# Attention values stored in four copies and loaded by one transfer over 128 partitions

## The chip, the cores and the metric

The kernel runs on one core of a Trainium2 chip. The metric is the device time of one execution in microseconds (us). Three runs of the kernel before gave 944.61, 942.52 and 940.28 us; the median is 942.52 us. The execution that was profiled took 940.05 us.

The engines are named as the profile names them: PE is TensorE (PEld its weight loads), DVE is VectorE, ACT is ScalarE, POOL is GpSimd, SP is SyncE. An engine name with a q, as SPq, is that engine's instruction queue issuing something such as a DMA.

## The reference

All arithmetic is float32. Three stages follow one another.

```
# attention: batch 4, heads 8, sequence 576, head dimension 64
scores = q @ k.T / sqrt(64) + bias(head, i, j)     # bias: a small MLP over log distances
attn   = softmax(scores);  x = attn @ v            # x becomes 2304 rows of 512
# routed experts: 8 experts, each token goes to the one with the highest gate logit
h = relu(x @ w1[e]);  x = gate * (h @ w2[e])       # 512 -> 1024 -> 512
# three-way maximum layer
u = max(x @ w1, x @ w2, x @ w3);  out = u @ w_out  # 512 -> 768 -> 512
```

The inputs are laid out on the host before the launch (function `lay_out`); this is outside the measured time.

## The kernel before, in words

**Order of the work.** A first stage builds the bias table (L72 to L218) and writes it to DRAM. Then attention runs head by head. The four batches are taken as two pairs, so each head has two units, u = 0 and u = 1, and there are 16 units in all. In each unit PE makes score tiles (L635, L643) into PSUM; DVE adds the bias and takes the row maximum (L779); ACT takes the exponential and the row sum (L833); DVE transposes 32x32 blocks (L791) into pT; PE multiplies pT with the values (L679); ACT copies the result out (L847) and PE turns it (L695). Heads 1 to 7 run in a loop on PE. After attention come the routing, the experts and the last layer.

**The values.** The DVE transpose works inside 32-partition blocks, so the key index of pT lies on 32 partitions, once in each of four quadrants that hold different query rows. The product at L679 therefore needs the same 32 rows of values in each quadrant: the tile v_raw[u] is 128 partitions of 2304 numbers (9216 bytes), and partitions 32a to 32a+31 are copies of one another. There are two such tiles, one per unit parity. The input holds one copy, 32 rows, per pair and head. `load_values` (L396) issues four DMAs from the SP queue, one per quadrant, all reading the same 32 rows; each adds 16 to the semaphore v_in[u], and PE waits for 64 per head (L667, with VALUE_LOADS of L394) before the first value product of a unit.

**The SP queue.** SP issues nearly all loads of attention, in a fixed order (L493 to L521). Per head it is: five bias tiles for the coming head, each as soon as DVE has read the tile it overwrites (`bias_rows`, L460); keys and queries of the next head for u = 0 (`keys_queries`, L401); values for u = 0 as soon as PE has finished with the tile (`values_rows`, L489, which waits for o_filled); keys and queries for u = 1; a store of an earlier head's output (`store_rows`, L372); values for u = 1; another store. Heads 1 to 5 or so also carry a load of expert weights. An instruction that waits holds everything behind it on SP. All these transfers share one hardware queue (q1) and the core's 16 DMA engines.

Of the kernel before, what the change touches and what calls it, by code (L numbers as in the profile page):

```python
# [26 lines left out]
BATCH, HEADS, SEQ, DH = 4, 8, 576, 64  # L27
HIDDEN = 32
# [3 lines left out]
PAIRS = BATCH // 2  # L32
# [198 lines left out]
KEY_BLOCKS = SEQ // HIDDEN  # L231
QUADRANTS = P // HIDDEN


def lay_out(inputs):

    arrays = {name: np.ascontiguousarray(inputs[name]) for name in _INS}

    def by_dimension(a):
        return a.reshape(PAIRS, 2, HEADS, SEQ, DH).transpose(0, 2, 1, 4, 3)

    turned = by_dimension(arrays["q"])
    queries = np.zeros((PAIRS, HEADS, 2, DH, FULL * P + 2 * REM), np.float32)
    queries[..., :FULL * P] = turned[..., :FULL * P]
    for b in range(2):  # L250
        queries[:, :, b, :, FULL * P + b * REM:FULL * P + (b + 1) * REM] = turned[:, :, b, :, FULL * P:]
    arrays["q"] = queries.reshape(PAIRS, HEADS, P, FULL * P + 2 * REM)
    arrays["k"] = np.ascontiguousarray(by_dimension(arrays["k"])).reshape(PAIRS, HEADS, P, SEQ)
    gate = np.zeros((2, DH, HEADS, 3, EXPERTS), np.float32)
    for b in range(2):
        gate[b, :, :, b, :] = gate[b, :, :, 2, :] = arrays["moe_w_gate"].reshape(HEADS, DH, EXPERTS).transpose(1, 0, 2)
    arrays["moe_w_gate"] = gate.reshape(P, HEADS, 3 * EXPERTS)
    values = arrays["v"].reshape(PAIRS, 2, HEADS, KEY_BLOCKS, HIDDEN, DH).transpose(0, 2, 4, 1, 3, 5)
    arrays["v"] = np.ascontiguousarray(values).reshape(PAIRS, HEADS, HIDDEN, 2 * KEY_BLOCKS * DH)
    return arrays  # L260


def build_attention(nc, sem, q, k, v, w1, b1, w2, bias_flat, identity_dram, routing, x_dram, x_stored, x_tok, x_tok_at, stage, early_weights, near_done, w2_done, first_weights, w1_done, stage_in, w_gate):
# [4 lines left out]
    with ExitStack() as ctx:  # L268
        def sb(name, shape, dt=F32):
            return ctx.enter_context(nc.sbuf_tensor(name, shape, dt))  # L270
# [4 lines left out]
        def sems(name, n):  # L275
            return [sem(f"{name}{i}") for i in range(n)]
# [10 lines left out]
        v_raw = [sb(f"v_raw{u}", [P, 2, KEY_BLOCKS, DH]) for u in range(2)]  # L287
# [26 lines left out]
        q_in, k_in, v_in = sems("q_in", 2), sems("k_in", 2), sems("v_in", 2)  # L314
# [76 lines left out]
            pool.wait_ge(tok_bias_made, 4)  # L391
            nc.gpsimd.tensor_tensor(routing["logits"][:], bias_of[:, 0], bias_of[:, 1], ALU.add).then_inc(gate_added, 1)

        VALUE_LOADS = 16 * QUADRANTS  # L394

        def load_values(eng, it, u):  # L396
            rows = v[u, bass.ds(it, 1)].rearrange("a j x -> (a j) x")
            for a in range(QUADRANTS):
                eng.dma_start(v_raw[u][a * HIDDEN:(a + 1) * HIDDEN].rearrange("p b c d -> p (b c d)"), rows).then_inc(v_in[u], 16)

        def keys_queries(sp, it, u):  # L401
            if not (isinstance(it, int) and it == 0):
# [47 lines left out]
        def sync_part(sp, later_loads):  # L450
# [38 lines left out]
            def values_rows(it, u):  # L489
                sp.wait_ge(o_filled, unit(it - 1, u) + 1)  # L490
                load_values(sp, it, u)

            for u in range(2):  # L493
                load_values(sp, 0, u)
                keys_queries(sp, 1, u)
                if u == 0:
                    sp.dma_start(turn_gate[:, 0, GATE:TURNED], identity_dram).then_inc(turn_gate_in, 16)
# [119 lines left out]
        def tensor_part(pe):  # L617
# [44 lines left out]
            def values(it, u, blocks, turned_beside=True):  # L662

                n = unit(it, u)
                if blocks[0] == 0:
                    pe.wait_ge(turned, TILES * n + TILES)
                    pe.wait_ge(v_in[u], VALUE_LOADS * it + VALUE_LOADS)  # L667
                    if not (isinstance(n, int) and n == 0):
# [1235 lines left out]
def build_program(nc, a):  # L1904
# [5 lines left out]
    with ExitStack() as ctx:  # L1910
# [8 lines left out]
        def sem(name):  # L1919
# [22 lines left out]
        early_weights = [(rows, slots[:, slot_of(0), near:near + CHUNK], slots[:, slot_of(0), rest:rest + CHUNK])  # L1942
                         for rows, near, rest in first[HALF_LOADS:]]
        attention = build_attention(nc, sem, a['q'], a['k'], a['v'], a['w1'], a['b1'], a['w2'], bias_flat, ident_dram, inputs,
                        x_dram, x_stored, x_tok, x_tok_at, stage, early_weights, near_done, w2_done, first_weights, w1_done, stage_in, a['moe_w_gate'])
        far = nc.alloc_sbuf_tensor_at("far_weights", [P, KD * FF2], F32R, offset=x_tok_at + 4 * RING * CHUNK)
# [53 lines left out]
```

## Time and profile before

| what | value |
|---|---|
| median of three runs | 942.52 us |
| profiled execution | 940.05 us |
| its span | 938.3 us |
| PE busy | 883.4 us (94%) |
| DVE busy | 535.4 us (57%) |
| ACT busy | 341.8 us (36%) |
| value loads | 64 DMAs of 288 KB, median 5.5 us to landing |
| all DMA traffic | 121.13 MB |

The span is the time from the first to the last instruction of the profiled execution; the profiled time is 1.75 us more. Busy shares are averages over stages that have different limits, so a change to attention is read from the stretch of attention (about 56 to 300 us of the span), not from the whole. In the queries by window, the DMA share is the mean busy share of the 16 DMA engines, where 1.0 is all of them; it can read a little over 1.0 because packets overlap.

### The profile page before, as it was taken

How to read it: one execution, taken by the hardware profiler on the slowest of the kernel's cores; microseconds unless marked ns; L12 is line 12 of the kernel's file. 1: busy time of each engine (PE TensorE's matmuls, PEld its weight loads, DVE VectorE, ACT ScalarE, POOL GpSimd, SP SyncE). 2: the span in 40 equal slices, each digit the busy share in tenths (PEclk: the TensorE clock that was granted, in tenths of full speed). 3: DMA queues.
4: the chain of work that ended last, by engine and by line, in shares of the span. 5: the costliest groups of instructions: out<-in, count | busy, mean ns of one | idle time of the engine just before them, and what ended most of it. 6: DMA issues, size and time to landing. Idle time of an engine off the chain costs nothing.

```text
span 938.3 us, 24929 instructions
## 1 busy us (share of the span) xinstructions
PE 883.4 (94%) x9803; PEld 759.1 (81%) x9803; DVE 535.4 (57%) x1008; ACT 341.8 (36%) x750; POOL 329.4 (35%) x347
## 2 busy tenths in 40 slices
PE   6877899998998799999999999999999999999998
PEld 3456677777776588888888888889999999999997
DVE  7987889999995754444444764454424242323231
ACT  6975677787775233220002321242010101111000
POOL 0235545543431698540004662676210202010100
PEclk9978999999999899999999999999999999999999
DMA  4789688888775886530003551562110102000001
GB/s 156 268 237 250 182 202 228 219 228 227 183 179 188 286 270 208 168 112 24 23 23 101 160 189 48 161 194 104 57 45 12 57 1 68 1 34 1 34 1 34
DMA packets 70715, 121.13 MB, mean 129 GB/s; under 512 B 26648, under 2 KB 29992, under 8 KB 68600
## 3 DMA queue, kind: packets, MB, share of 16 engines
q1 hardware_dynamic: 46440, 74.04, 27.2%
q10 hardware_dynamic: 18784, 30.56, 10.9%
q0 software_dynamic: 5424, 15.58, 5.1%
q8 instruction: 49, 0.80, 0.4%
q14 instruction: 18, 0.15, 0.0%
HBM read 93.25 MB, written 26.90 MB: 128 GB/s over the span
## 4 chain that ended last, share of the span: by engine, by line
PE 73%; DVE 11%; issue 7%; POOL 3%; ACT 2%; DMA 1%; DVEq 1%; ACTq 0%; POOLq 0%
PE moe_banks L1577 24%; PE moe_banks L1498 14%; PE moe_banks L1532 13%; PE moe_banks L1594 8%; PE o_ps L679 5%; DVE hid L153 4%; DVE pT L791 3%; PE s_ps L643 3%; DVE probs L779 2%; PE moe_banks L1516 2%; POOL slots L1306 2%; PE moe_banks L1480 1%; DMA x_behind<-x_rows_by_tile,source 1%; ACT x_tok L874 1%; PE s_ps L635 1%
## 5 line engine op out<-in xcount | busy, mean ns | idle before, releaser
L1306 POOL TENSOR_TENSOR slots<-x_tok,slots 128x512 fp32r<-128x512 f32 (+1 forms) x116 | 140.8, 1253 | 152.7 <-ACT slots L1397 152.5
L1577 PE MATMUL moe_banks<-yT,slots 128*128 128x384 f32 x1080 | 193.1, 334 | 0.0
L1577 PEld LDWEIGHTS moe_banks<-yT,slots 128*128 128x128 f32 x1080 | 187.9, 188 | 0.5
L1397 ACT CAST slots<-x_tok 128x512 fp32r<-128x512 f32 (+1 forms) x116 | 67.7, 602 | 239.6 <-PE moe_banks L1498 124.2
L1498 PE MATMUL moe_banks<-slots,xT 128*128 x600 | 145.6, 399 | 0.6 <-issue 0.6
L1532 PE MATMUL moe_banks<-slots,hT 128*128 x600 | 140.4, 390 | 1.1 <-POOL slots L1306 0.6
L1532 PEld LDWEIGHTS moe_banks<-slots,hT 128*128 128x128 f32 x600 | 112.5, 188 | 25.0 <-issue 1.7
L1498 PEld LDWEIGHTS moe_banks<-slots,xT 128*128 128x128 f32 x600 | 112.4, 191 | 24.1 <-issue 1.0
L833 ACT ACTIVATE probs<-probs,negmax 128x576 f32<-128x576 f32 x144 | 111.1, 772 | 57.1 <-DVE negmax L779 55.9
L779 DVE CUSTOM_DVE_ANT_0 probs<-s_ps,bias 128x576 f32<-128x576 f32 x144 | 103.5, 752 | 23.0 <-PE s_ps L643 15.6
L679 PE MATMUL o_ps<-pT,v_raw 32*64 32x160 f32 (+1 forms) x4608 | 98.0, 295 | 13.2 <-issue 6.2
L791 DVE STREAM_TRANSPOSE pT<-probs 128x576 f32<-128x576 f32 x144 | 104.0, 757 | 0.0
L679 PEld LDWEIGHTS o_ps<-pT,v_raw 32*64 32x64 f32 x4608 | 79.1, 131 | 25.3 <-issue 23.7
L1830 DVE TENSOR_TENSOR best<-best,moe_banks 128x384 f32<-128x384 f32 x36 | 19.9, 554 | 132.0 <-PE moe_banks L1577 128.0
L1350 POOL DMA_INDIRECT out<-o,out_row_of x15 | 14.7, 982 | 198.7 <-ACT o L1435 198.7
L643 PE MATMUL s_ps<-kT,qT 64*128 64x288 f32 x720 | 65.8, 316 | 13.7 <-DVE negmax L779 12.1
L536 POOL TENSOR_TENSOR kT<-k_raw,kT 128x576 fp32r<-128x576 f32 x16 | 28.1, 1757 | 139.1 <-ACT kT L839 139.1
L1594 PE MATMUL moe_banks<-wo,u 128*128 128x512 f32 x324 | 76.5, 393 | 0.0
L643 PEld LDWEIGHTS s_ps<-kT,qT 64*128 64x128 f32 x720 | 51.5, 191 | 28.9 <-issue 14.6
L1428 ACT COPY best<-moe_banks 128x384 f32<-128x384 f32 x33 | 15.8, 479 | 152.8 <-PE moe_banks L1577 152.7
L1733 DVE COPY y<-moe_banks 128x512 f32<-128x512 f32 x25 | 17.3, 691 | 92.9 <-PE moe_banks L1532 92.9
L1594 PEld LDWEIGHTS moe_banks<-wo,u 128*128 128x128 f32 x324 | 60.1, 188 | 12.2
(186 smaller groups left out, 1015.6 us busy)
## 6 DMA issues: line engine op xcount, KB each, us to landing
x_tok<-in_moe_w ACTq DMA_DIRECT2D x96, 256.0 KB, 3.1
v_raw<-in_v SPq DMA_DIRECT2D x64, 288.0 KB, 5.5
bias_table<-staged SPq DMA_DIRECT2D x36, 296.0 KB, 3.1
bias<-bias_table SPq DMA_DIRECT2D x32, 288.0 KB, 5.5
result_rows<-y SPq DMA_DIRECT2D x25, 256.0 KB, 2.2
q_raw<-in_q SPq DMA_DIRECT2D x16, 320.0 KB, 3.8
k_raw<-in_k SPq DMA_DIRECT2D x16, 288.0 KB, 3.0
x_tok<-in_moe_w ACTq DMA_DIRECT2D x24, 192.0 KB, 2.5
```

The costliest lines, as they stand in the source:

```text
L153: last = nc.vector.tensor_scalar(hid[:, s % RING, q, 0:n], both[:, 0:n], scale[:, u:u + 1], nb1[:], ALU.mult, ALU.max)
L643: last = nc.tensor.matmul(s_ps[:, slot, half, 0:HALF], qT[u][a][lanes, s * P:(s + 1) * P], kT[u][c][lanes, keys], start=(n == 0), stop=ends)
L679: last = nc.tensor.matmul(o_ps[b * DH:(b + 1) * DH, a, columns], v_raw[u][lanes, b, c, :], pT[u][lanes, tiles, c * HIDDEN:(c + 1) * HIDDEN ...
L779: nc.vector.tensor_tensor_reduce(probs[:, step, b * SEQ:(b + 1) * SEQ].rearrange("p (a j) -> p a j", a=2), s_ps[:, slot, :, 0:HALF], bias[ ...
L791: nc.vector.transpose(pT[u][:, turned_tile(s, b), :], probs[:, step, b * SEQ:(b + 1) * SEQ]).then_inc(turned, 1)
L833: nc.scalar.activation(row, row, ACT.Exp, bias=negmax[:, 2 * step + b:2 * step + b + 1], scale=-1.0, accum_out=sums[:, u, tile:tile + 1]). ...
L1306: nc.gpsimd.tensor_tensor(rest, raw(n, rows), near.bitcast(F32), ALU.subtract).then_inc(part_done(e, part)[0], 1)
L1397: nc.scalar.copy(near, raw(n, rows)).then_inc(near_done, 1)
L1498: return nc.tensor.matmul(h_ps[:, side, :], xT[t % 2][:, a, d * P:(d + 1) * P], weights(parity, b, d * FF + side * BANK), start=first, sto ...
L1532: last = nc.tensor.matmul(y_ps, hT[:, a, f * P:(f + 1) * P], weights(parity, b, 2 * PER_W + f * MODEL), start=(f == 0 and n == 0), stop=(f ...
L1577: last = nc.tensor.matmul(u_ps[m], final_weight(far, slots, m, d, a, f), yT[:, c, d, :], start=(d == 0 and k == 0), stop=(d == KD - 1 and ...
L1594: last = nc.tensor.matmul(o_ps[j], u[:, c, f, j * P:(j + 1) * P], wo[:, a, f, :], start=(f == 0 and k == 0), stop=(f == KF2 - 1 and k == 2))
```

## The change

On the host, the value array is tiled four times along the 32 rows, so that in DRAM each pair and head has 128 rows of 2304 numbers. On the core, `load_values` issues one DMA of 128 partitions in place of four of 32 partitions, and PE waits for 16 per head and not 64. Bytes moved into SBUF are the same; no other instruction is changed.

```
     values = arrays["v"].reshape(PAIRS, 2, HEADS, KEY_BLOCKS, HIDDEN, DH).transpose(0, 2, 4, 1, 3, 5)
-    arrays["v"] = np.ascontiguousarray(values).reshape(PAIRS, HEADS, HIDDEN, 2 * KEY_BLOCKS * DH)
+    values = np.ascontiguousarray(values).reshape(PAIRS, HEADS, HIDDEN, 2 * KEY_BLOCKS * DH)
+    arrays["v"] = np.tile(values, (1, 1, QUADRANTS, 1))
     return arrays
...
-        VALUE_LOADS = 16 * QUADRANTS
+        VALUE_LOADS = 16
 
         def load_values(eng, it, u):
-            rows = v[u, bass.ds(it, 1)].rearrange("a j x -> (a j) x")
-            for a in range(QUADRANTS):
-                eng.dma_start(v_raw[u][a * HIDDEN:(a + 1) * HIDDEN].rearrange("p b c d -> p (b c d)"), rows).then_inc(v_in[u], 16)
+            rows = v[u, bass.ds(it, 1)].rearrange("a p x -> (a p) x")
+            eng.dma_start(v_raw[u][:].rearrange("p b c d -> p (b c d)"), rows).then_inc(v_in[u], 16)
```

The order of instructions on SP at the start of attention, where the last bias tile of head 0 is followed by the values of both units (v_raw0, v_raw1) and the keys and queries of head 1:

```order
 L135 DMA bias_table<-staged_63 128x592
 L457 DMA bias<-bias_table 64x576 x2
-L399 DMA v_raw0<-in_v 32x2304 x4
+L399 DMA v_raw0<-in_v 128x2304
 L405 DMA k_raw0<-in_k 128x576
 L406 DMA q_raw0<-in_q 128x640
 L497 DMA turn_gate<-identity 128x128
-L399 DMA v_raw1<-in_v 32x2304 x4
+L399 DMA v_raw1<-in_v 128x2304
 L405 DMA k_raw1<-in_k 128x576
 L406 DMA q_raw1<-in_q 128x640
```

Each group of four value DMAs has become one, at the same place between the same neighbours. The second place is SP's loop over the later heads, from the queries of u = 0 to the first instruction of the keys of u = 1; the rows named ISA and REGISTER_ALU are waits and the arithmetic of their counts:

```order
 L406 DMA q_raw0<-in_q 128x640
 L399 ISA
-L399 DMA v_raw0<-in_v 32x2304 x4
+L399 DMA v_raw0<-in_v 128x2304
 L403 REGISTER_ALU
 L405 ISA
```

Here too four DMAs are one, and the waits ahead and behind stay. On PE the order of instructions is the same; on DVE, ACT and POOL only line numbers below the edit move by one.

## Rows read from the trace of the kernel before

**Rows 1.** The page, first line.

```profile
span 938.3 us, 24929 instructions
```

**Rows 2.** Windows by stage: us, busy us (instructions) by engine, clock, DMA share, GB/s.

```profile
56.00:130.00 74.00, 58.58 (x1350) 47.96 (x1349) 59.83 (x136) 49.34 (x127) 40.23 (x59) 0.88 0.78 209
130.00:256.00 126.00, 114.44 (x3284) 94.45 (x3276) 117.78 (x267) 97.15 (x263) 61.90 (x79) 1.00 0.83 220
256.00:300.00 44.00, 39.28 (x1083) 32.65 (x1073) 33.84 (x80) 29.72 (x84) 11.50 (x23) 1.00 0.64 174
300.00:938.30 638.30, 626.22 (x3257) 558.86 (x3255) 273.09 (x406) 119.19 (x206) 208.68 (x179) 0.99 0.29 91
```

**Rows 3.** Waits of DVE, 70 to 300 us: total us, times, longest.

```profile
DVE probs L779 <- PE s_ps L643: 14.7, 32, 1.9
DVE slots L763 <- ACT slots L910: 7.6, 2, 5.0
DVE probs L779 <- PE s_ps L635: 4.0, 2, 2.0
```

**Rows 4.** Waits of PE, 70 to 300 us.

```profile
PE s_ps L643 <- DVE negmax L779: 10.9, 31, 1.7
PE o_ps L679 <- issue: 6.2, 5, 2.2
```

**Rows 5.** Line 399, the value loads: issue ns min/median/max, and landing.

```profile
L399 SPq DMA_DIRECT2D v_raw<-in_v x64: 310/421/1600, 63.4 to 271.5; - x64
DMA to landing us min/median/max: 3.5/5.5/12.3
```

**Rows 6.** Timeline of SP, 50 to 300 us: start, us, what it issued.

```profile
161.13 1.72 SPq L399 DMA_DIRECT2D v_raw<-in_v  x4
163.36 6.75 SPq L454 DMA_DIRECT2D bias<-bias_table  x4
...
174.67 1.72 SPq L399 DMA_DIRECT2D v_raw<-in_v  x4
184.56 0.35 SPq L405 DMA_DIRECT2D k_raw<-in_k  x1
```

**Rows 7.** Timeline of PE, 190 to 208 us: idle time before it in brackets.

```profile
192.85 1.62 PE L679 MATMUL o_ps<-pT,v_raw 32*64 32x160 f32 x80 [0.42 <-ACT x_tok L877]
```

**Rows 8.** DMA in 175.6 to 176.6 us, traffic and the issues' landing.

```profile
DMA packets 162, 0.36 MB, mean 358 GB/s; under 512 B 15, under 2 KB 15, under 8 KB 162
...
v_raw<-in_v SPq DMA_DIRECT2D x2, 288.0 KB, 7.3
```

**Rows 9.** DMA in 178.6 to 179.6 us, traffic and share of the queue.

```profile
DMA packets 34, 0.20 MB, mean 203 GB/s; under 512 B 12, under 2 KB 12, under 8 KB 12
...
q1 hardware_dynamic: 34, 0.20, 96.0%
```

**Rows 10.** DMA in 179.6 to 180.6 us, traffic.

```profile
DMA packets 40, 0.25 MB, mean 249 GB/s; under 512 B 13, under 2 KB 13, under 8 KB 13
```

**Rows 11.** DMA issues in 163.3 to 163.8 us: landing of a bias tile.

```profile
bias<-bias_table SPq DMA_DIRECT2D x1, 288.0 KB, 7.2
```

**Rows 12.** Timeline of DVE, 158 to 190 us: the next head's first bias addition.

```profile
173.31 0.76 DVE L779 CUSTOM_DVE_ANT_0 probs<-s_ps,bias 128x576 f32<-128x576 f32 x1 [0.20 <-DVE pT L791]
```

**Rows 13.** Timeline of PE in the first passes: three pauses inside value products.

```profile
82.68 1.04 PE L679 MATMUL o_ps<-pT,v_raw 32*64 32x160 f32 x38 [2.17 <-issue]
...
98.88 0.53 PE L679 MATMUL o_ps<-pT,v_raw 32*64 32x160 f32 x15 [1.95 <-issue]
...
115.70 1.06 PE L679 MATMUL o_ps<-pT,v_raw 32*64 32x128 f32 x45 [1.16 <-issue]
```

**Rows 14.** Windows around two of these pauses, columns as in Rows 2.

```profile
78.00:82.00 4.00, 2.52 (x82) 1.84 (x71) 3.00 (x7) 2.46 (x6) 3.91 (x4) 1.00 1.03 236
...
95.00:100.00 5.00, 3.05 (x95) 2.49 (x92) 3.34 (x7) 3.04 (x8) 4.29 (x7) 1.00 0.36 78
```

## The prediction

> **What bounds the kernel now.** I read the page first for the span of 938.3 us [rows 1], then the windows by stage, because the change touches attention alone [rows 2]. From 300 us to the end, 638.3 us or 68% of the span, PE is busy for 626.22 us, and no value load is left: the last is issued at 271.5 us and the slowest of all 64 lands after 12.3 us, so all are in by about 284 us [rows 5]. That stage can change only through when it begins. In the repeating part of attention, 130 to 256 us, DVE is busy 117.78 of 126 us (93%) and PE 114.44 (91%) [rows 2]. These two set the pace: DVE adds bias and transposes without a break, and what little it waits, it waits for PE.
>
> The DMA engines look loaded in the same stretch, share 0.83 at 220 GB/s [rows 2], and this is what tempts one to expect a gain. So the next view is the list of waits. DVE's three largest in 70 to 300 us are 14.7 and 4.0 us for scores from PE and 7.6 us for an ACT result [rows 3]; the bias tiles, its only DMA input, are not among them. PE waits 10.9 us for DVE and 6.2 us for "issue", in five pauses [rows 4]; a value load is not among them. A loaded resource for which nobody waits costs nothing, and the question becomes how much slack each transfer has.
>
> **The change, part by part.** The profiled execution took 940.05 us, which is 1.75 us more than its span; it lies 2.47 us under the median 942.52. I make the sum against 940.05 and carry the difference to the median.
>
> *Issue on SP.* Four issues take 1.72 us [rows 6]; one issue over 128 partitions, that of the keys, takes 0.35 us [rows 6]. So 16 value loads free about 16 x 1.37 = 22 us of SP. None of it is on the path: SP then reaches its next wait earlier. Where it comes free for good is behind the values of u = 1. There the next head's first bias tile, which SP issues at 163.36, after the values of 161.13 and a store [rows 6], would go out up to 1.37 us sooner. It lands 7.2 us later, at 170.56 [rows 11], and DVE needs it at 173.31, where its row names a DVE transpose as what it waited for [rows 12]. It has 2.75 us to spare now and would have 4.1 after. Value: 0.
>
> *The transfer itself.* One value load is 4 x 288 KB = 1.18 MB [rows 5]. While little else than values is in flight (12 or 13 of some 35 packets are small), the engines move 203 and 249 GB/s with the queue's share at 96% [rows 9, 10]; with keys, queries and weights in flight, all over 128 partitions, they moved 358 GB/s three microseconds earlier [rows 8]. So the new transfer's cost is not in the trace, and I bound it: at 203 GB/s, as now, it takes 5.8 us; at 358 GB/s, 3.3 us. I take 3.3, the row nearest in form (128 partitions). Sixteen loads then free up to 16 x 2.5 = 40 us of the 16 engines' time, about a sixth of attention.
>
> The Trainium skill (SBUF — State Buffer, section "Door 1: The DMA port swizzle") says that partitions 0 to 31 reach 8 of SBUF's 16 DMA ports and 128 partitions all of them, and gives 189 and 328 GB/s for transfers of 1 MiB. The trace agrees, with 203 against 358, and no run here shows the new form. By the page's rate for 128 partitions the load would take an estimated 3.6 us, and the sum would be the same; what the page bears on is rival C below, which it speaks against.
>
> *Who gains from it.* PE. The values issued at 174.67 are used by the product that starts at 192.85 [rows 6, 7]. The two DMAs issued last in that group land after 7.3 us (median) [rows 8], at about 176.4 + 7.3 = 183.7 even if the last went out at 176.4. That is 9 us before they are used, and PE's row names ACT, not a DMA, as what it waited for. Landing earlier changes nothing there. The wait of PE for 16 in place of 64 counts is the same wait.
>
> *The first passes.* In the first heads there is more at stake, because PE pauses inside a run of value products for 2.17, 1.95 and 1.16 us with no semaphore as the reason ("issue") [rows 13]. Within such a run the program has no wait, so I read these as instructions that were not there yet; each falls where PE meets that code for the first time. If their fetch queues behind data in the DMA engines, emptier engines would shorten it. From one side this is worth all three, 5.3 us; from the other nothing, or even a little loss, since the same data now comes in a denser burst. The nearest rows: around the first pause the DMA share is 1.03, around the second 0.36, and yet the pauses are 2.17 and 1.95 us [rows 13, 14]. Traffic explains at most their difference, 0.2 us. I take 0.3 us for it and the other small effects, rounded up.
>
> The Trainium skill (DMA: Bandwidth & Descriptors, section "Queues, rings and completion order") says that each DMA engine takes the queues with work in turn, packet by packet, so a fetch on a queue of its own passes the backlog of another. The two pauses agree with it. By it the sum for the pauses is about 0, and rival A below is unlikely; by a plain line in order of arrival it would be up to 2.2 us for the first.
>
> *Sum:* 0 (SP) + 0 (landing) - 0.3 (first passes) = -0.3 us: 939.75 us against 940.05, or 942.2 us against the median.
>
> **The rivals.**
>
> *A, the backlog holds the first passes.* For it: engines full at 78 to 82 us [rows 14] just when PE pauses 2.17 us, with both first value loads and two sets of keys and queries shortly before. Against it: the 1.95 us pause with the engines two thirds empty. If only the first pause goes, 942.5 - 2.2 = 940.3 us; if all three go, 942.5 - 5.3 = 937.2 us.
>
> *B, slower: the one transfer is slower than the four, and the next head's first bias tile comes late.* The bias tile is behind the values in the same queue, and it is the transfer with the least slack: 2.75 us, plus 1.37 us from the earlier issue. So it decides from the point at which the one transfer takes 4.1 us longer than the four. Should it use half of the 16 engines at the present rate of each (203 / 16 = 12.7 GB/s), it would move 102 GB/s and take 11.6 us, 5.8 longer. DVE would then stall 5.8 - 4.1 = 1.7 us in each of the seven later heads: 12 us, 954.5 us. For it: nothing in the trace shows a 128-partition transfer of rows as long as 9216 bytes. Against it: the keys, over 128 partitions too, run in windows of 358 GB/s.
>
> *C, the change doesn't do what it says:* the long rows, not the 32 partitions, are what keeps the values at 203 to 249 GB/s. Then the transfer takes as long as before and only SP's issues go. The time is 942.5 us, no change.
>
> **How the numbers follow.** Forecast 0.76, A with one pause 0.06, A with all three 0.08, B 0.07, C 0.03. About 0.5%, 4.7 us here, is what a measurement can tell from no change. A with all three passes it (937.2 against a limit of 937.8), and B does on the other side (limit 947.2). So faster 0.08, slower 0.07, same 0.76 + 0.06 + 0.03 = 0.85. The predicted time is the forecast's, 942.2 us. The runs of before spread from 2.2 us under to 2.1 over their median; the forecast with that spread reaches from 940 to 944.3. The range goes from 938.5, which takes in A with one pause and its spread, to 945.5, which allows a drift of the median between two measurements and a small loss in the first passes; it leaves out A with all three and B, 0.15 together.
>
> **What would show it.** In the profile after: 16 value loads of 1152 KB from SP, each issue near 0.4 us; windows of values alone near 350 GB/s and no longer 203 to 249; the DMA share of 130 to 256 us down from 0.83 to about 0.66, since the 40 us freed are 0.17 of the 240 us of attention; DVE still busy for about 117.8 of 126 us there, so that a head takes as long as before; the three pauses of PE in the first passes nearly as long as now. The prediction is wrong if a head of the repeating part gets shorter or longer by more than a few tenths of a us, if PE or DVE shows a DMA as what it waited for in attention, or if the stage from 300 us on begins more than 2 us earlier or later. The rate would show C: values still near 203 to 249 GB/s.

## The result, and the profile after

The changed kernel takes 937.62 us (median of 8 runs, 935.79 to 939.48); the kernel before, measured beside it, takes 943.06 us (8 runs, 940.28 to 944.61). The ratio is 0.994, with a 95% interval of 0.9923 to 0.9958: 5.4 us or 0.6% faster. The prediction was 942.2 us, within 938.5 to 945.5, "same" at 0.85. It was wrong: the time lies 0.9 us below the range. In size, what came is, to 0.4 us, the rival that had 0.08: all three pauses of the first passes go, 937.2 us. In the profile below, one of the three stayed.

The eight times of the changed kernel lie in two groups, four around 936.5 us and four around 938.9. Its profiled execution (939.48 us) is the slowest of the eight, and that of before (940.05) lies under all eight of its times. This pair of profiles is therefore only 0.6 us apart and shows a tenth of the gain; three more profiles of the changed kernel and one more of the kernel before were taken for that reason and stand with the experiments.

The first line of the page and the windows by stage of the changed kernel (us, then busy us and instructions of PE, its weight loads, DVE, ACT and POOL, the granted clock, DMA share, GB/s):

```profile
span 937.7 us, 24869 instructions
...
56.00:130.00 74.00, 60.35 (x1390) 49.61 (x1376) 61.10 (x139) 49.41 (x127) 40.99 (x62) 0.86 0.65 210
130.00:256.00 126.00, 114.34 (x3260) 94.35 (x3260) 117.75 (x269) 97.79 (x264) 61.07 (x76) 1.00 0.70 221
...
300.00:937.70 637.70, 624.83 (x3253) 557.45 (x3251) 273.70 (x403) 117.80 (x204) 208.94 (x179) 0.99 0.29 90
```

Beside [rows 2]: in 130 to 256 us the DMA share fell from 0.83 to 0.70, and DVE is busy for 117.75 us as against 117.78. Nothing in the repeating part got faster.

The value loads in the changed kernel: issue times (ns, min/median/max) and landing; then two places of SP's timeline (start, us); then DMA traffic in 178 to 179 us, when the values are alone in flight:

```profile
L399 SPq DMA_DIRECT2D v_raw<-in_v x16: 327/333/586, 64.1 to 269.3; - x16
...
DMA to landing us min/median/max: 5.7/6.3/10.9
```

```profile
160.21 0.33 SPq L399 DMA_DIRECT2D v_raw<-in_v  x1
161.06 8.16 SPq L454 DMA_DIRECT2D bias<-bias_table  x4
```

```profile
DMA packets 47, 0.42 MB, mean 417 GB/s; under 512 B 1, under 2 KB 1, under 8 KB 2
...
q1 hardware_dynamic: 47, 0.42, 98.2%
```

An issue takes 0.33 us where four took 1.72 [rows 6]. With the queue as full as then (98.2% beside 96.0%) the engines now move 417 GB/s and not 203 or 249 [rows 9, 10].

PE's waits of the changed kernel in 70 to 300 us (total us, times, longest), and its timeline in the first passes:

```profile
PE s_ps L643 <- DVE negmax L779: 11.1, 32, 1.7
...
PE o_ps L679 <- issue: 3.8, 2, 3.0
```

```profile
80.14 1.95 PE L679 MATMUL o_ps<-pT,v_raw 32*64 32x160 f32 x80
...
93.96 1.43 PE L679 MATMUL o_ps<-pT,v_raw 32*64 32x160 f32 x65
98.44 0.53 PE L679 MATMUL o_ps<-pT,v_raw 32*64 32x160 f32 x15 [3.05 <-issue]
...
98.89 1.67 PE L635 MATMUL s_ps<-kT,qT 128*128 128x288 f32 x6
```

Against [rows 13], the first pause (2.17 us at 82.68) is gone: 80 products run through. The third (1.16) is gone too. The second stayed in this execution and grew from 1.95 to 3.05 us. Behind it the six score products take 1.67 us, and the granted clock shows why:

```profile
99.20:102.40 3.20, 3.20 (x56) 2.49 (x55) 1.62 (x4) 0.82 (x2) 1.88 (x2) 0.50 0.38 142
```

After the pause TensorE is granted half its clock, the 1.2 GHz level, for these 3.2 us. The pause costs more than its own length: from its end to the run of 80 products at 103.38 us PE takes 4.94 us, and 3.62 for the same instructions in the kernel before, at full clock.

The end of each unit (half a head) can be read from DVE's reciprocals at line 800. The first and the fourth of before, of the changed kernel, and of another execution of the changed kernel (936.74 us):

```profile
71.44 0.22 DVE L800 RECIPROCAL inv<-inv 128x9 f32<-128x9 f32 x1
...
120.74 0.21 DVE L800 RECIPROCAL inv<-inv 128x9 f32<-128x9 f32 x1
```

```profile
72.09 0.22 DVE L800 RECIPROCAL inv<-inv 128x9 f32<-128x9 f32 x1
...
119.85 0.21 DVE L800 RECIPROCAL inv<-inv 128x9 f32<-128x9 f32 x1
```

```profile
72.93 0.22 DVE L800 RECIPROCAL inv<-inv 128x9 f32<-128x9 f32 x1
...
116.59 0.21 DVE L800 RECIPROCAL inv<-inv 128x9 f32<-128x9 f32 x1
```

From the first to the fourth reciprocal it is 49.30 us before, 47.76 after, and 43.66 in the execution without a long pause. The units behind these three take 13.8 and 13.6 us in turn, and the last two 13.3 and 11.8, in every kernel, so this sum of three units is the measure used below.

### The profile page after: what moved, and what is told of

Read it like the earlier page. It is cut to its first block, busy times and chain, and to the rows that moved or that the text cites. A ratio compares the mean times of both kernels' runs of the same rounds, so it can differ in the third digit from the quotient of the medians.

```text
span 937.7 us, 24869 instructions
## 1 busy us (share of the span) xinstructions
PE 882.9 (94%) x9803; PEld 757.1 (81%) x9803; DVE 536.8 (57%) x1008; ACT 342.0 (36%) x750; POOL 330.6 (35%) x347
## 4 chain that ended last, share of the span: by engine, by line
PE 71%; DVE 12%; issue 7%; POOL 4%; ACT 3%; DMA 2%; DVEq 1%; ACTq 0%; SPq 0%; POOLq 0%
PE moe_banks L1577 24%; PE moe_banks L1532 13%; PE moe_banks L1498 13%; PE moe_banks L1594 8%; PE o_ps L679 5%; DVE hid L153 4%; DVE pT L791 3%; PE s_ps L643 3%; POOL slots L1306 3%; DVE probs L779 2%; PE moe_banks L1516 2%; PE moe_banks L1480 1%; DMA x_behind<-x_rows_by_tile,source 1%; ACT x_tok L874 1%; PE s_ps L635 1%
## 5 line engine op out<-in xcount | busy, mean ns | idle before, releaser
L643 PE MATMUL s_ps<-kT,qT 64*128 64x288 f32 x720 | 65.9, 316 | 13.8 <-DVE negmax L779 12.3
```

Of the source, the lines that this page charges most:

```text
L643: last = nc.tensor.matmul(s_ps[:, slot, half, 0:HALF], qT[u][a][lanes, s * P:(s + 1) * P], kT[u][c][lanes, keys], start=(n == 0), stop=ends)
```

## The experiments

All kernels have the four stored copies of the changed kernel unless the text says otherwise. They were timed beside the kernel before on the same chip, but not all of them on one chip, so the ratios are to be compared and not the medians. "Three units" is the time from the first to the fourth reciprocal in the one profiled execution.

| kernel | values of head 0, head 1, later heads | median us | ratio to before (95%) | three units, us |
|---|---|---|---|---|
| before (two profiles) | narrow, narrow, narrow | | | 49.3, 50.5 |
| four_copies | narrow, narrow, narrow | 943.42 | 0.9997 (0.9983 to 1.0012) | 52.3 |
| cols_late | narrow, narrow, wide | 943.45 | 0.9985 (0.9972 to 0.9998) | 50.7 |
| cols_zero | wide, narrow, narrow | 943.32 | 0.9996 (0.9981 to 1.0011) | 50.2 |
| cols_one | narrow, wide, narrow | 939.8 | 0.9954 (0.994 to 0.9967) | 45.5 |
| cols_first | wide, wide, narrow | 939.0 | 0.9951 (0.9933 to 0.9968) | 45.2 |
| cols_all | wide, wide, wide | 938.36 | 0.9946 (0.993 to 0.9961) | 45.1 |
| strided | all heads, every fourth partition | 937.78 | 0.9935 (0.9918 to 0.9952) | 44.5 |
| changed kernel (four profiles) | one transfer | 937.62 | 0.994 (0.9923 to 0.9958) | 47.8, 48.0, 44.1, 43.7 |

Narrow is 32 neighbouring partitions a transfer, wide is 128 partitions.

**Four copies, four transfers, or 128 partitions.** The change did three things at once, and two kernels part them. *cols_all* keeps four transfers of 288 KB, each over 128 partitions and a quarter of the columns; *four_copies* keeps four of 32 partitions, each from its own copy. (Code is cut here and below, and the remarks behind # are added.)

```diff
+            quarter = 2 * KEY_BLOCKS * DH // QUADRANTS
+            for a in range(QUADRANTS):
+                part = slice(a * quarter, (a + 1) * quarter)          # cols_all
+                eng.dma_start(tile[:, part], rows[:, part]).then_inc(v_in[u], 16)
...
+                part = slice(a * HIDDEN, (a + 1) * HIDDEN)            # four_copies
+                eng.dma_start(tile[part], rows[part]).then_inc(v_in[u], 16)
```

> Four value transfers per load stay, each over all 128 partitions with a quarter of the columns (rows of 2304 bytes), from four stored copies. Theory 1 (rate: transfers over 32 partitions move at half rate, the backlog makes PE's instructions late in the first heads): the full gain, ratio 0.993 to 0.996, about 938 us. Theory 2 (number of issues on SP): no gain, ratio 1.000, about 943 us.

> The value array has four copies, but four transfers of 32 partitions load them, each from its own copy. Theory 1 (rate by the form of the transfer): no gain, ratio 1.000 within 0.002, value packets of 9216 bytes as long as before. Theory 3 (four reads of the same DRAM rows at one time are slow): the full gain, ratio 0.994.

Measured: 0.9946 and 0.9997. The layout with copies is worth nothing beyond its interval (0.9983 to 1.0012), and the number of issues is worth nothing that shows either: four transfers over 128 partitions gain what the one gains. PE's pauses in four_copies are those of before:

```profile
84.83 1.04 PE L688 MATMUL o_ps<-pT,v_raw 32*64 32x160 f32 x38 [2.67 <-issue]
...
101.83 0.53 PE L688 MATMUL o_ps<-pT,v_raw 32*64 32x160 f32 x15 [1.48 <-issue]
...
119.86 1.46 PE L688 MATMUL o_ps<-pT,v_raw 32*64 32x128 f32 x45 [1.37 <-issue]
```

**128 partitions at once, or merely partitions that are spread.** *strided* has four transfers of 32 partitions again, each of every fourth one.

```diff
+            for a in range(QUADRANTS):
+                eng.dma_start(tile[a::QUADRANTS], rows[a::QUADRANTS]).then_inc(v_in[u], 16)
```

> Four transfers of 32 partitions each, but every fourth partition (a, a+4, a+8 and so on), so that each reaches over all 128; same number of issues, same rows of 9216 bytes, four copies. If it matters which partitions a transfer writes (ports): 16 engines at over 350 GB/s in windows of values and the full gain, ratio 0.994. If what matters is that a transfer has only 32 partitions: rate 203 to 249 GB/s as before and ratio 1.000.

Measured: 0.9935, as the changed kernel. The DMA share in the repeating part, last but one in the row, falls as well, at nearly the same GB/s; four_copies, behind it, stays at 0.81:

```profile
130.00:256.00 126.00, 114.17 (x3218) 94.13 (x3203) 117.47 (x271) 98.96 (x269) 58.92 (x74) 1.00 0.69 218
```

```profile
130.00:256.00 126.00, 114.74 (x3305) 94.80 (x3294) 117.75 (x270) 99.27 (x269) 61.57 (x76) 1.00 0.81 213
```

The single packet of 9216 bytes says the same: in 130 to 256 us its median length is 0.68 us in the kernel before and in four_copies, and 0.35 in strided and in the changed kernel. So which partitions a transfer reaches sets its rate, not how many. The Trainium skill (SBUF — State Buffer, section "Door 1: The DMA port swizzle") has the port follow from bits of the partition number: partitions 0 to 31 reach 8 of the 16 ports, and every fourth partition, worked out from those bits, all of them. The packets agree, 0.68 us beside 0.35.

**First heads or later heads.** *cols_first* loads heads 0 and 1 by columns over 128 partitions and the rest as before; *cols_late* does the reverse.

```diff
+            by_columns = isinstance(it, int) and it <= 1     # cols_first; cols_late: not this
```

> The values of heads 0 and 1 by four transfers over 128 partitions (quarter of the columns each), the six later heads by four transfers of 32 partitions as before. Theory 1 (first heads: PE's instructions come late behind the values): nearly the full gain, ratio 0.994 to 0.996. Theory 4 (a little in every head): a quarter of it, ratio 0.998 to 0.999.

> The reverse of cols_first: heads 0 and 1 by four transfers of 32 partitions as before, the six later heads by four transfers over 128 partitions. Theory 1 (only the first heads count): no gain, ratio 0.999 to 1.001, although most value loads are of the fast form. Theory 4 (a little in every head): three quarters of the gain, ratio 0.996.

Measured: 0.9951 and 0.9985. The repeating part of cols_first is as loaded as before, and the time is gained all the same:

```profile
130.00:256.00 126.00, 114.28 (x3246) 94.22 (x3232) 117.63 (x269) 98.62 (x267) 59.38 (x75) 1.00 0.82 219
```

The loads of the later heads are worth 0.15% at the point value of cols_late, whose interval reaches from 0.9972 to 0.9998, and its later units are no shorter than before (13.8 and 13.6 us); those of the first two heads carry the rest.

**Head 0 or head 1.** Only the loads of one head are wide (`it == 0`, `it == 1`).

> Only the two value loads of head 0 over 128 partitions, the other fourteen by four transfers of 32 partitions. Theory 1 with the pauses tied to the loads just ahead of them: PE's first pause (near 80 us) goes, the second (near 97 us) stays; about half of the gain, ratio 0.996 to 0.998. If head 1's loads matter alone: ratio 1.000.

> Only the two value loads of head 1 over 128 partitions, head 0 and the six later heads by four transfers of 32 partitions. Theory 1 as it now stands (a block of PE's instructions is fetched when PE enters the block before it, and waits behind value data then in flight): the first pause stays near 2 us, the second falls under 1.2 us and the third goes; ratio 0.996 to 0.998. If both heads are needed for any gain: 1.000. If head 1 alone is what counts: 0.994 to 0.995.

Both expectations missed, in opposite directions: cols_zero 0.9996, cols_one 0.9954. PE's pauses in cols_zero, then in cols_one:

```profile
100.65 0.53 PE L688 MATMUL o_ps<-pT,v_raw 32*64 32x160 f32 x15 [3.62 <-issue]
...
118.40 1.06 PE L688 MATMUL o_ps<-pT,v_raw 32*64 32x128 f32 x45 [1.12 <-issue]
```

```profile
84.73 1.04 PE L688 MATMUL o_ps<-pT,v_raw 32*64 32x160 f32 x38 [2.32 <-issue]
```

Each head's loads hold the pauses of its own time: head 0's the first, head 1's the second and third. But the pauses do not add. With the first gone and head 1 still narrow, PE comes about 2 us earlier to the second block of instructions, whose packet goes out hardly earlier (41.2 us after the first bias addition, as against 41.4 and 41.7 in the two profiles of before); the pause grows to 3.62 us and the clock falls behind it (a unit of 18.73 us, the longest of all the second units profiled). With the first kept and head 1 wide, the later block is in time, and three units take 45.5 us, as with both heads wide (45.2). All of the gain that these two kernels show hangs on the two loads of head 1.

**Are the missing things instructions?** If a pause comes at the border of a block of instructions, it moves when instructions are added ahead of it. Both kernels get more one-column matmuls at the program's start.

```diff
-        for q in range(G):
+        for q in [*range(G)] * 6:
```

> The kernel before with 20 more matmuls (40 more instructions of PE, weight loads included) at the start of the bias stage, repeats of the four one-column matmuls that stand there; the result is the same. If PE's pauses are blocks of instructions that come late, each pause moves 20 matmuls earlier in the program: the first from after 42 of a run of 80 to after 22, the second from after 65 to after 45. Rival (PE waits for data, or for something else at a fixed instruction): the pauses stay after 42 and 65.

> The changed kernel with the same 20 more matmuls at the start. If PE's pauses are blocks of instructions that come late: the one pause of the changed kernel moves from after 65 of 80 to after 45 of 80. Rival: it stays after 65.

The added lines are 40 matmul records of the trace (80 instructions with their weight loads: 25009 as against 24929), not the 20 that the expectation counted. In the changed kernel the second pause stood after 65 of 80 products. In its shifted form:

```profile
96.96 0.77 PE L679 MATMUL o_ps<-pT,v_raw 32*64 32x160 f32 x25
98.77 1.31 PE L679 MATMUL o_ps<-pT,v_raw 32*64 32x128 f32 x55 [1.04 <-issue]
```

It comes after 25 of 80, 40 records earlier, the number added, and shift_before has it at the same place. The first pause, in shift_before:

```profile
82.29 1.64 PE L679 MATMUL o_ps<-pT,v_raw 32*64 32x160 f32 x80
84.86 1.06 PE L679 MATMUL o_ps<-pT,v_raw 32*64 32x160 f32 x44
88.33 0.79 PE L679 MATMUL o_ps<-pT,v_raw 32*64 32x128 f32 x4 [2.42 <-issue]
```

It does not stand where the expectation put it, after 2 of that 80, but 78 + 6 + 44 = 128 records on (the 6 are score products between the two runs). 128 matmuls with their weight loads are 256 instructions: the pauses stand on the borders of blocks of that size, and here the earlier border was passed in time and the next was not. Each was executed once (949.44 and 943.68 us); their totals were not taken apart. From the last unit to the end they take 3.5 and about 2 us longer than the unshifted kernels, so the added instructions move more than these borders.

**How a block arrives.** The trace lists blocks of instructions as packets on queues of their own. Those of q8, 16 KB each, are read here as PE's, since one stands 2.2 to 2.7 us ahead of the end of each of the pauses of PE in value products that are named here. Traffic of the changed kernel in 95 to 96 us, and in 95.9 to 96.1, the slices of the second window being 5 ns:

```profile
DMA packets 4, 0.03 MB, mean 28 GB/s; under 512 B 1, under 2 KB 1, under 8 KB 1
...
q1 hardware_dynamic: 4, 0.03, 6.6%
...
DMA  0000000000000000000000190000000000000000
GB/s 0 0 0 0 0 0 0 0 0 0 0 0 0 0 0 0 0 0 0 0 0 0 1 3277 0 0 0 0 0 0 0 0 0 0 0 0 0 0 0 0
...
q8 instruction: 1, 0.02, 29.7%
```

Most of the 16 engines are empty by then. What is left is the tail of head 1's value load, three packets of 9216 bytes and one of 4, together 6.6% of the engines' time, about one engine's worth. In the 23rd slice a 4-byte packet begins, and in the very next slice the block of instructions goes out (3277 GB/s for 5 ns are 16 KB); 2.4 us later, at 98.44, PE runs on. In after_3, an execution of the same kernel without a long pause, the block goes out in 95.0 to 95.2 us, and there too the slice of 3277 stands right behind a slice of 1:

```profile
GB/s 0 0 0 0 0 0 1 1843 0 0 1843 0 0 0 1 3277 0 1843 0 0 0 0 0 0 0 0 0 0 0 1843 0 0 0 0 0 0 1843 0 0 0
...
q8 instruction: 1, 0.02, 29.6%
```

Here other value packets are still running (1843 GB/s for 5 ns are 9216 bytes, one packet of values). In all four profiles of the changed kernel the block at this border starts 2 or 3 ns after a 9216-byte packet has ended and 6 ns after a 4-byte packet has begun. What differs is which of the value packets that is: in the first two profiles it is the last of the load, so that the block goes 40.8 and 40.9 us after the first bias addition; in the other two, 15 (after_3) and 7 (after_4) value packets of the load start behind the block, which goes at 38.7 and 37.6 us. The block before it goes at nearly the same time in the first and the fourth (86.61 and 87.14 us), the block in question at 96.02 and 94.06. In the two profiles of before, and in four_copies, cols_late and cols_zero, whose loads of head 1 are narrow, it starts 2 or 3 ns after a 9216-byte packet as well. In after_3 and after_4 so many packets end (42 and 24 within half a microsecond of the block) that a single coincidence would prove nothing; in the first two it is 5.

**The same kernels again.** Unchanged copies, for the scatter of profiles.

> The changed kernel once more, for a second profile. Theory 1: the first pause is gone again; the second is 0.5 to 3 us, and where it is short, TensorE's clock does not fall after it and the units of head 0 and 1 are some 3 us shorter in total than in the first profile.

> The kernel before once more, for a second profile. Theory 1: three pauses of 1 to 3 us at the same places; if the clock falls after one or more of them, the time is 2 to 4 us above the first profile's 940.05 us.

> The changed kernel a third time. Its eight times fall in two groups, near 936.6 and 938.9 us, and both profiles so far are from the slower half. Theory 1: a profile of the faster group has the second pause under 2 us and no fall of the clock after it; the units of heads 0 and 1 are then some 3 us shorter. If the pause is 3.05 us there too, the two groups come from elsewhere.

> The changed kernel a fourth time, with the same expectation as after_3.

One execution each: 941.54, 942.61, 937.42 and 936.74 us. The pause at the second border is 3.05 us in the first two profiles of the changed kernel, absent in after_3 and 0.30 in after_4; three units take 47.8, 48.0, 44.1 and 43.7 us. So in the changed kernel the block comes late in some executions and in time in others, about 4 us apart over these units. That the two groups of its eight times are these two cases is not shown: only profiled executions show the pause, the groups are 2.4 us apart and not 4, and after_3 and after_4 ran on another chip than after_2. In before_2 all three pauses are there, and the clock falls behind the second (the 1.2 GHz level from 101.2 to 104.6 us):

```profile
83.89 1.04 PE L679 MATMUL o_ps<-pT,v_raw 32*64 32x160 f32 x38 [1.53 <-issue]
...
100.11 0.53 PE L679 MATMUL o_ps<-pT,v_raw 32*64 32x160 f32 x15 [1.98 <-issue]
...
117.89 1.06 PE L679 MATMUL o_ps<-pT,v_raw 32*64 32x128 f32 x45 [1.15 <-issue]
```

**Does any traffic do it?** *beside* is the changed kernel with a second transfer of 1152 KB, from DRAM to DRAM, behind each value load of head 0. Nothing else is changed but that SP waits for the two extra transfers before it goes on to the loads that follow those of attention.

```diff
+            if isinstance(it, int) and it == 0:
+                eng.dma_start(beside[u], rows).then_inc(beside_in[u], 16)
...
+            for u in range(2):
+                sp.wait_ge(beside_in[u], 16)
```

> The changed kernel, and behind each of head 0's two value loads one more transfer of the same 1152 KB from DRAM to a DRAM tensor that nobody reads (this is extra work that the reference does not need; the output is the same). Theory 1 (PE's instructions wait behind data in the DMA engines): PE's pause near 80 us returns with 1 to 3 us and the time rises by 2 to 5 us over the changed kernel, ratio to before 0.996 to 1.000. Rival (the form of the write into SBUF disturbs PE itself, not the queue): no rise, ratio 0.994.

Measured: 938.61 us, 0.9944 (0.9928 to 0.9959), three units 44.9 us. The expected loss of 2 to 5 us did not come, though the engines are full, share 0.93 in 80 to 90 us, where the changed kernel has 0.57:

```profile
80.00:90.00 10.00, 8.75 (x265) 7.03 (x255) 8.15 (x17) 4.95 (x13) 6.33 (x12) 0.90 0.93 312
```

```profile
89.20 1.33 PE L685 MATMUL o_ps<-pT,v_raw 32*64 32x160 f32 x59 [0.71 <-issue]
```

The block went out 3.2 us later than in the changed kernel (30.21 us after the first bias addition, not 27.0), but only 0.71 us of that reached PE. Here PE needed 5.2 us for the block ahead of it (83.28 to 88.49 us); the packet went out 3.4 us after PE had entered that block and PE ran on 2.5 us later, together 0.7 us too late. The rival in the expectation, that the form of the write disturbs PE and not the queue, forecast the same total, so the total does not decide. The packet does: when it went out, late, no value load was in flight. The extra transfers had ended at 83.6 us, and what ran then were the packets of 2304 bytes (rows of bias tiles and keys) behind them. So data other than values can hold a block too.

**The load of head 1 at another time.** *later_v* issues head 1's first value load behind the keys, queries and weights that follow it; *gated_v* lets it wait for a later unit.

```diff
-                values_rows(it, 0)
+                if it > 1:
+                    values_rows(it, 0)
...
+                if it == 1:
+                    values_rows(it, 0)
```

```diff
+                if it == 1:
+                    sp.wait_ge(q_near, unit(1, 1) + 1)
                 values_rows(it, 0)
```

> The changed kernel with one value load moved: that of head 1, u = 0, goes out behind the keys, queries and weights of u = 1 (about 97.5 us) and not ahead of them (about 88 us). Theory 1: PE's pause near 97 us, which is all that is left of the three, shrinks or goes; 1 to 2.5 us faster than the changed kernel, ratio to before 0.991 to 0.993. Rival: the pause stays at 1 to 3 us, so it is no matter of the load at 88 us; ratio 0.994.

> The changed kernel, where head 1's value load for u = 0 waits for ACT's copy of the next queries, and so goes out at about 94 us and not 88 us. Theory 1: the pause near 97 us falls to under 0.8 us and no wait for values comes in its place; 0 to 2 us faster than the changed kernel, ratio to before 0.992 to 0.994. Rival: the next block's fetch then waits instead, and the pause only moves: ratio 0.994 to 0.996.

Measured: 939.6 us, 0.9955 (0.994 to 0.9971), and 939.75 us, 0.9953 (0.9937 to 0.9969), three units 46.3 and 46.4 us. PE's pause at 97 us is gone in both, and another takes its place, in later_v and in gated_v:

```profile
107.89 2.52 PE L682 MATMUL o_ps<-pT,v_raw 32*64 32x160 f32 x80 [1.64 <-DMA v_raw<-in_v]
```

```profile
102.91 1.03 PE L681 MATMUL o_ps<-pT,v_raw 32*64 32x128 f32 x35 [1.83 <-issue]
```

In later_v the values themselves are now late; in gated_v a later border is hit, as the rival in its expectation had it. That moving this one load moves the pause shows that the load holds the block; neither place is better than that of the changed kernel. No version tried beats it beyond the intervals.

**How long a block waits.** The traces also show when PE enters the block ahead of the late one: 256 instructions back from the second border stand, as the trace lists them, 127 matmuls with their weight loads and two other instructions: 65 products of the run in which PE stops, 12 score products and 50 products of the run ahead of it. So PE enters that block after 30 of the run of 80 that starts at 91.42 us in the changed kernel and at 92.61 in gated_v, that is at 91.9 and 93.1 us (to some 0.2 us: the trace gives instructions in order of time, and a few may stand elsewhere in the program). The packet of the next block goes out at 96.02 and at 93.89, the only packet of its microsecond in gated_v:

```profile
91.42 1.62 PE L679 MATMUL o_ps<-pT,v_raw 32*64 32x160 f32 x80 [0.41 <-ACT x_tok L877]
```

```profile
92.61 1.62 PE L681 MATMUL o_ps<-pT,v_raw 32*64 32x160 f32 x80 [0.41 <-ACT x_tok L879]
...
GB/s 0 0 0 0 0 0 0 0 0 0 0 0 0 0 0 0 0 0 0 0 0 0 0 0 0 0 0 0 0 0 0 0 0 0 0 655 0 0 0 0
...
q8 instruction: 1, 0.02, 5.9%
```

| first load of head 1 | from PE's entry to the packet, us | pause at the second border, us |
|---|---|---|
| issued later (gated_v, later_v) | 0.8, 1.1 | none |
| wide (beside, cols_one, after_3, after_4) | 1.0, 1.2, 1.3, 1.6 | 0 to 0.04, after_4 0.30 |
| wide (strided, cols_all, cols_first) | 1.9, 1.9, 2.2 | 0.61, 0.87, 1.12 |
| narrow (four_copies, cols_late, before, before_2, cols_zero) | 2.3, 2.5, 2.8, 3.0, 4.4 | 1.48, 1.73, 1.95, 1.98, 3.62 |
| wide (changed kernel, after_2) | 4.1, 4.2 | 3.05, 3.05 |

The pause is as long as the packet is late: it follows the middle column at a distance of 0.8 to 1.3 us. (Strided and the changed kernel count as wide here.) With the load out of the way the packet goes out about 1 us after PE's entry, and in gated_v the next block, which meets the moved load, goes out 4.2 us after. At the first border the entry is followed by the packet after 4.2 to 4.3 us in the five profiles with narrow loads of head 0 and after 1.1 to 2.5 in the eleven with wide ones; at the third it is 3.3 to 3.7 us in the five with narrow loads of head 1 and 1.0 to 2.3 in the others.

## Why the prediction was wrong, point by point

*What bounds the kernel*: right. The repeating part did not move (DVE 117.75 us of 126), and no value load or bias tile is among what PE or DVE of the changed kernel waits for in 70 to 300 us. From the last unit to the end all profiles of unshifted kernels agree within 1.3 us.

*Issue on SP*: right. 0.33 us an issue (0.35 assumed), worth nothing, as cols_all shows, which keeps all 64 issues and the gain.

*The transfer itself*: right in kind. 390 to 417 GB/s where 350 was forecast, and a share of 0.70 where 0.66 was.

*Who gains from it*: right for the later heads. cols_late puts their part at 0.15%, and its interval at 0.28% at most; in its profile no later unit is shorter.

*The first passes*: this step failed. The prediction put it so: "Traffic explains at most their difference, 0.2 us", since the DMA share was 1.03 around the first pause and 0.36 around the second [rows 14], with pauses of 2.17 and 1.95 us. Two things were wrong in it. First, the window of the second pause, 95 to 100 us, lies mostly behind the moment that counts. The late block's packet goes out at 96.28 us, in the 17th slice of 96.2 to 96.4, and until 95 us the engines were as full as around the first pause:

```profile
90.00:95.00 5.00, 4.36 (x108) 3.73 (x109) 5.00 (x12) 4.69 (x16) 0.58 (x1) 1.00 1.10 278
```

```profile
GB/s 0 0 0 0 0 1 0 1 0 0 0 0 0 0 0 1 3278 0 0 0 1 0 0 0 0 0 1 0 0 0 0 0 0 1 0 1 1843 1 0 1
...
q8 instruction: 1, 0.02, 43.9%
```

From 92 us to the packet the share is 0.97, and from there to 100 us 0.26. So the two pauses that were compared as one with full and one with empty engines both had full engines ahead of them. Second, the share is a mean over 16 engines, and one engine with a backlog is 0.06 of it: in the changed kernel the block goes out 3 ns behind the tail of one value load, which is 6.6% of the engines' time. The packet is also earlier than the pause's end by 2.4 to 2.6 us (80.27 us for the pause that ends at 82.68 [rows 13]). The pauses were rightly read as missing instructions; what they waited for was misread. Nearly all of the gain is this term: 5.4 us where 0.3 was taken, and the three pauses had been priced at 5.3.

That the sum of the pauses nearly equals the gain is partly chance. The second pause comes back in some executions of the changed kernel, and a long pause also costs the clock: in the changed kernel's profile TensorE ran at the half level from 99.1 to 102.5 us, behind a pause of 3.05, about 1.3 us more. The prediction left this cost out. Over the three units the profiles with narrow loads of head 1 (before twice, four_copies, cols_late, cols_zero) average 50.6 us, and the four of the changed kernel 45.9: 4.7 us, which covers the gain of 5.4 within its interval (4.0 to 7.3 us).

*The rule used against rival A*: the Trainium skill (DMA: Bandwidth & Descriptors, section "Queues, rings and completion order") has each engine take its queues in turn, a whole packet at a time, with some 9 to 17 descriptors as typical of a packet. The prediction concluded from it that a fetch passes the backlog of another queue. What the trace calls a packet is here 9216 bytes in 0.35 us; if that is one descriptor, which no run here shows, one turn of the page's rule is an estimated 3.1 to 5.9 us. The measured delays, 1.3 to 4.2 us from PE's entry in four profiles of one kernel and about 1 us with the load out of the way, are no longer than that, so, read this way, the rule gave no ground for calling rival A unlikely; the measurement decides. Another page (Runtime: NRT & Kernel Launch, section "Instruction fetch mechanics") has blocks of 16 KiB or 256 instructions, which the shifted kernels confirm, and calls the cost of crossing a border mostly hidden. In this code, run for the first time, it was hidden at most borders, and 0.3 to 3.6 us at those where the block came late.

*Rivals B and C*: refuted by the rate, 417 GB/s, and B also by the later units, which are as long as before (13.8 and 13.6 us).

*What stays open.* Whether the block travels on the engine whose packets end just before it: the times fit, but the trace does not name the engine of a packet, so this is argued and not shown. With it, why the block comes behind the last packet of the load in some executions of the changed kernel and not in others. And why cols_zero, whose three units took 2 us less than those of four_copies, has no better ratio; the profiles of one kernel scatter by 1 to 4 us.

## What to carry to other kernels

A transfer for which no engine waits can still cost time, through the blocks of instructions that travel on the same DMA engines; where a profile shows PE waiting for "issue" inside a run without waits, in code that runs for the first time, look at the instruction packets and at what is in flight in the few microseconds before they go out, not at a mean DMA share over the pause. Let a transfer reach partitions spread over the whole of SBUF (128 of them, or every fourth), and check first the loads beside code that is new to an engine. Do not add up pauses: one that goes lets the engine arrive earlier at the next, so test them one head at a time; and when times fall into groups, take more than one profile.

## What the runs showed of the hardware that was not expected

- Four transfers of 32 neighbouring partitions each, together covering all 128, run at half the rate even when queued together (203 and 249 GB/s [rows 9, 10]); four of every fourth partition do not (0.35 us for a packet of 9216 bytes, where four_copies takes 0.68).
- A block of PE's 256 instructions that PE waits for is in use 2.2 to 2.7 us after its packet of 16 KB goes out, and one that came late stopped PE for up to 3.6 us. The packet went out about 1 us after PE had entered the block ahead of it where little was in flight (0.8 us in gated_v, 1.1 in later_v), and up to 4.4 us after where a value load was (cols_zero).
- A pause of 3.05 us in the changed kernel was followed by 3.4 us at the 1.2 GHz level, and so was one of 1.98 us in before_2; one of 1.95 us at the same place in the kernel before was not. The length of the pause alone does not decide it: in four_copies those of 1.48 and 1.37 us were followed by it too (from 103.3 and 120.4 us on), and one of 2.32 us in cols_one was not.
